# The fold of the second router into the down weights moved from the first mixture to the convolution stage, and the mixtures' weight splits moved behind reads and routing

**Trace summary.** The page is one execution under the profiler, slowest core; times in us unless marked ns, Lnnn a source line. Parts: engine busy times, 40 slices in busy tenths (PEclk is TensorE's granted clock), DMA queues, the critical chain, the costliest instruction groups (busy, mean ns, idle before and its releaser), DMA issues. The chain is left out here.

```text
span 1210.3 us, 27275 instructions
## 1 busy us (share of the span) xinstructions
PE 1117.2 (92%) x8549; PEld 1093.5 (90%) x8550; DVE 636.3 (53%) x1896; ACT 450.2 (37%) x847; POOL 461.7 (38%) x576
## 2 busy tenths in 40 slices
PE   6988974899999999999919999999999999999997
PEld 6877873899999999999919999999999999999997
DVE  3777763466666656656734444444444444444444
ACT  3343331443434444344414333333333333333333
POOL 3777774332323333233323333333333333333334
PEclk9889775999999999999969999999999999999999
DMA  6455445433333342442243111111111111111111
GB/s 159 125 155 151 129 122 166 139 85 112 86 102 109 85 124 70 121 119 59 59 122 107 43 40 41 45 41 40 40 40 40 40 40 43 40 41 43 40 40 28
DMA packets 85580, 97.91 MB, mean 81 GB/s; under 512 B 26738, under 2 KB 76230, under 8 KB 85554
## 3 DMA queue, kind: packets, MB, share of 16 engines
q1 hardware_dynamic: 68362, 67.04, 21.4%
q0 software_dynamic: 15072, 28.47, 7.0%
q10 hardware_dynamic: 2120, 2.09, 0.5%
HBM read 65.79 MB, written 33.54 MB: 82 GB/s over the span
## 5 line engine op out<-in xcount | busy, mean ns | idle before, releaser
L884 PE MATMUL p_h<-xt,w_up 128*128 128x256 f32 x3600 | 461.9, 286 | 15.8 <-ACT xt L956 10.0
L884 PEld LDWEIGHTS p_h<-xt,w_up 128*128 128x128 f32 x3600 | 449.9, 191 | 20.6 <-ACT xt L956 12.3
L897 PE MATMUL p_y<-w_dn,hid_hi 128*128 128x384 f32 (+1 forms) x1440 | 443.1, 369 | 0.0
L977 ACT ACTIVATE hid_hi<-p_h 128x512 fp32r<-128x512 f32 x360 | 214.7, 597 | 512.0 <-PE p_h L884 509.0
L1075 DVE SCALAR_TENSOR_TENSOR hid_lo<-p_h,hid_hi 128x512 fp32r<-128x512 f32 x360 | 247.6, 691 | 206.9 <-ACT hid_hi L977 206.4
L893 PE MATMUL p_y<-w_dn,hid_lo 128*128 128x192 f32 (+1 forms) x1440 | 350.9, 254 | 0.0
L893 PEld LDWEIGHTS p_y<-w_dn,hid_lo 128*128 128x128 f32 x1440 | 273.8, 191 | 0.0
L897 PEld LDWEIGHTS p_y<-w_dn,hid_hi 128*128 128x128 f32 x1440 | 270.5, 188 | 0.7
L831 POOL DMA_INDIRECT out<-y_out,idx x114 | 112.2, 984 | 244.0 <-DVE y_out L1068 223.5
L824 POOL TENSOR_TENSOR split<-ahead,split 128x256 fp32r<-128x256 f32 x94 | 64.2, 683 | 300.7 <-ACT split L960 300.5
L1061 DVE TENSOR_SCALAR y_lo<-p_y,kept 128x192 f32<-128x192 f32 x114 | 42.3, 413 | 184.2 <-PE p_y L897 184.2
(11 more groups left out here) (190 smaller groups left out, 1137.5 us busy)
## 6 DMA issues: line engine op xcount, KB each, us to landing
ahead<-buckets SPq DMA_DIRECT2D x94, 202.0 KB, 2.4
x_in<-in_x SPq DMA_DIRECT2D x16, 672.0 KB
stage<-in_w SPq DMA_DIRECT2D x11, 768.0 KB
kept<-buckets SPq DMA_DIRECT2D x33, 202.0 KB, 2.7
stage<-in_w SPq DMA_DIRECT2D x11, 512.0 KB
stage<-in_w SPq DMA_DIRECT2D x22, 256.0 KB
x_in<-in_w_t SPq DMA_DIRECT2D x9, 512.0 KB, 7.4
x_in<-in_w_t SPq DMA_DIRECT2D x9, 256.0 KB, 8.8
```

The costliest lines, as they stand in the source:

```text
L884: mm = nc.tensor.matmul(o, w_up[:, slot, w, f * P:(f + 1) * P], xt[:, a * UNIT:(a + 1) * UNIT], start=(m == 0), stop=(m == len(terms) - 1))
L897: mm = nc.tensor.matmul(p_y[:, t, 0:2 * COLS], hid_hi[:, f, c], w_dn[:, slot, f, :, 0:COLS], start=(f == 0), stop=(f == FT - 1))
L977: nc.scalar.activation(hid_hi[:, 2 * b:2 * b + 2, :], p_h[:, b % HB, :].rearrange("p (f c) -> p f c", f=2), ACT.Relu).then_inc(hi_done, 1)
```

**Timings so far.**

- time, median of 3: 1229.87 us
- profiled execution: 1211.97 us, span 1210.3 us
- PE busy: 1117.2 us (92%)
- DVE, ACT, POOL busy: 636.3, 450.2, 461.7 us
- mean granted TensorE clock: 0.949
- convolution stage, with the change to the next: 0 to about 209 us
- first mixture: about 209 to 612 us
- second mixture: about 638 to 1210 us
- scatters of the convolution stage: x128, 122.2 us busy, 955 ns each

**Task.**

```python
# x (4, 3584, 192): causal 7-tap convolution, softmax of the taps, one set of taps for each of 8 heads
out = np.einsum('hk,bskhg->bshg', w, x_unf)
x = out.reshape(14336, 192)

# first mixture: 8 experts, D = 192, F = 1024; only tokens with x @ w_skip > 0
e_idx = argmax(xc @ w_gate); gate_w = softmax(...)[e_idx]
y[mask] = gate_w[mask, None] * (np.maximum(xc[mask] @ w1[e], 0.0) @ w2[e])
x = xc + y            # the other tokens pass through

# second mixture: all tokens, 8 experts, a bias for the modality on the logits
e_idx = argmax(x @ w_gate + modality_bias[modality_id])
out[mask] = gate_w[mask, None] * (np.maximum(x[mask] @ w1[e], 0.0) @ w2[e])
```

**Patch.** The fold of expert e now runs in the convolution stage, half of it (4 f) in each step, in the bank of the ranks; the turned weights get two tiles of their own, loaded in every second step ahead of the x tile. Results wait in `w_fold` for all experts, and GpSimd copies one expert's into the down weights' tile with the other splits. In a step, the ranks move behind the second convolution, VectorE's lo parts of x before the destinations, and ScalarE's exp before the reads of the convolution. In both mixtures' first units the weight splits now stand behind the work of the unit itself on each engine: on ScalarE behind the read of the transposed rows and the split of the rows, on VectorE behind the route, on GpSimd behind the split of the rows and the send.

```diff
-        w2_turned = x_in[:, :, :, :].rearrange("p s t d -> p (s t d)")[:, 0:2 * F].rearrange("p (c f) -> p c f", c=2)
...
+        w2_turned = [sb(f"w2_turned{i}", [P, 2, F]) for i in range(2)]
+        w_fold = sb("w_fold", [P, E, FT, 2, E], F32R)
...
-        def load_turned(sp, e):
+        def load_turned(sp, e, half):
+
+            if not (isinstance(e, int) and e < 2):
+                sp.wait_ge(fold_ready, e - 1)
+                passed(sp)
             src = w2_t[bass.ds(e, 1), :, :] if not isinstance(e, int) else w2_t[e:e + 1, :, :]
-            sp.dma_start(w2_turned[:, 0, :], src[0, 0:DA, :]).then_inc(turned_loaded, 16)
-            sp.dma_start(w2_turned[0:DB, 1, :], src[0, DA:D, :]).then_inc(turned_loaded, 16)
-
-        def fold(pe, bank, f):
-
-            o, c = bank[:, f * E:(f + 1) * E], slice(f * P, (f + 1) * P)
-            nc.tensor.matmul(o, w2_turned[:, 0, c], gates[:, 0, 1 + E:NL], start=True, stop=False)
-            mm = nc.tensor.matmul(o, w2_turned[0:DB, 1, c], gates[0:DB, 1, 1 + E:NL], start=False, stop=True)
-            if f == FT - 1:
+            sp.dma_start(w2_turned[half][:, 0, :], src[0, 0:DA, :]).then_inc(turned_loaded[half], 16)
+            sp.dma_start(w2_turned[half][0:DB, 1, :], src[0, DA:D, :]).then_inc(turned_loaded[half], 16)
+
+        def fold(pe, bank, e, half, part):
+
+            if part == 0:
+                pe.wait_ge(turned_loaded[half], (e // 2 + 1) * 32 if isinstance(e, int) else (e - half) * 16 + 32)
+            for f in range(part * FT // 2, (part + 1) * FT // 2):
+                o, c = bank[:, f * E:(f + 1) * E], slice(f * P, (f + 1) * P)
+                nc.tensor.matmul(o, w2_turned[half][:, 0, c], gates[:, 0, 1 + E:NL], start=True, stop=False)
+                mm = nc.tensor.matmul(o, w2_turned[half][0:DB, 1, c], gates[0:DB, 1, 1 + E:NL], start=False, stop=True)
+            if part == 1:
                 mm.then_inc(fold_ready, 1)
 
-        def fold_hi(act, bank, slot, nth):
-            act.wait_ge(fold_ready, nth)
-            nc.scalar.activation(w_dn[:, slot, :, 0, D:D + E], bank[:, 0:FT * E].rearrange("p (f j) -> p f j", j=E),
-                                 ACT.Copy).then_inc(fold_hi_done, 1)
-
-        def fold_lo(dve, bank, slot, nth):
-            dve.wait_ge(fold_hi_done, nth)
-            nc.vector.tensor_tensor(w_dn[:, slot, :, 1, D:D + E], bank[:, 0:FT * E].rearrange("p (f j) -> p f j", j=E),
-                                    w_dn[:, slot, :, 0, D:D + E].bitcast(F32), ALU.subtract).then_inc(fold_lo_done, 1)
+        def folded(e, lo):
+            at = slice(e, e + 1) if isinstance(e, int) else bass.ds(e, 1)
+            return w_fold[:, at, :, lo, :].rearrange("p o f j -> p (o f) j")
+
+        def fold_hi(act, bank, e):
+            act.wait_ge(fold_ready, e + 1)
+            nc.scalar.activation(folded(e, 0), bank[:, 0:FT * E].rearrange("p (f j) -> p f j", j=E), ACT.Copy).then_inc(fold_hi_done, 1)
+
+        def fold_lo(dve, bank, e):
+            dve.wait_ge(fold_hi_done, e + 1)
+            nc.vector.tensor_tensor(folded(e, 1), bank[:, 0:FT * E].rearrange("p (f j) -> p f j", j=E), folded(e, 0).bitcast(F32),
+                                    ALU.subtract).then_inc(fold_lo_done, 1)
+
+        def put_fold(pool, slot, e):
+            at = slice(e, e + 1) if isinstance(e, int) else bass.ds(e, 1)
+            nc.gpsimd.tensor_copy(w_dn[:, slot, :, :, D:D + E], w_fold[:, at, :, :, :].rearrange("p o f h j -> p (o f) h j").bitcast(F32))\
+              .then_inc(fold_put, 1)
...
+            p_fold = p_rank[:, 256:256 + FT * E]
+
+            def folding(i, b, k):
+                h = i - 1
+                e = h // 2 if isinstance(i, int) else b * 2 + (k - 1) // 2
+                return e, ((k - 1) // 2) % 2, (k + 1) % 2
...
+                        if k % 2 == 0 and not (isinstance(i, int) and i == 0):
+                            load_turned(sp, i // 2 if isinstance(i, int) else b * 2 + k // 2, (k // 2) % 2)
...
+                    load_turned(sp, 0, 0)
                     load_weights(sp, 0)
...
-                    sp.wait_ge(conv_ready, NG * 4)
-                    load_turned(sp, 0)
                     write_tails(sp, 0, range(0, E, 2), tails_sp[0])
...
                     steps(pool, scatter)
+                    pool.wait_ge(fold_lo_done, 1)
+                    put_fold(pool, 0, 0)
...
+                        if k % 2 == 1 and not (isinstance(i, int) and i < 1):
+                            pe.wait_ge(fold_lo_done, i // 2 + 1 if isinstance(i, int) else b * 2 + (1 if k == 1 else 0))
...
                         conv(i, b, k, 0)
-                        if not static or i >= 2:
-                            ranks(i - 2, b, (k - 2) % GB)
                         if not static or i >= 1:
                             transpose(i - 1, b, (k - 1) % GB, 0)
                             transpose(i - 1, b, (k - 1) % GB, 1)
                         conv(i, b, k, 1)
+                        if not static or i >= 2:
+                            ranks(i - 2, b, (k - 2) % GB)
                         if not static or i >= 1:
                             logits(i - 1, b, (k - 1) % GB)
+                            if not static or i >= 2:
+                                pe.wait_ge(dest_done, i - 1)
+                            e, half, part = folding(i, b, k)
+                            fold(pe, p_fold, e, half, part)
                         conv(i, b, k, 2)
                         conv(i, b, k, 3)
 
                     steps(pe, step)
-                    ranks(NG - 2, B - 1, GB - 2)
                     transpose(NG - 1, B - 1, GB - 1, 0)
                     transpose(NG - 1, B - 1, GB - 1, 1)
+                    ranks(NG - 2, B - 1, GB - 2)
                     logits(NG - 1, B - 1, GB - 1)
+                    pe.wait_ge(dest_done, NG - 1)
+                    fold(pe, p_fold, E - 1, 1, 1)
                     ranks(NG - 1, B - 1, GB - 1)
-                    pe.wait_ge(conv_read, NG * 4)
-                    pe.wait_ge(turned_loaded, 32)
-                    for f in range(FT):
...
                             hi_xt(i - 1, b, (k - 1) % GB, 0)
                             hi_xt(i - 1, b, (k - 1) % GB, 1)
+                            exps(i - 1, b, (k - 1) % GB)
                         for v in range(4):
                             read_conv(i, b, k, v)
-                        if not static or i >= 1:
-                            exps(i - 1, b, (k - 1) % GB)
+                            if v == 1 and k % 2 == 0 and not (static and i == 0):
+                                fold_hi(act, p_fold, folding(i, b, k)[0])
...
+                            lo_xt(i - 1, b, (k - 1) % GB, 0)
+                            lo_xt(i - 1, b, (k - 1) % GB, 1)
                         if not static or i >= 2:
                             dest(i - 2, b, (k - 2) % GB)
                         if not static or i >= 1:
-                            lo_xt(i - 1, b, (k - 1) % GB, 0)
-                            lo_xt(i - 1, b, (k - 1) % GB, 1)
                             route(i - 1, b, (k - 1) % GB)
+                            if k % 2 == 0:
+                                fold_lo(dve, p_fold, folding(i, b, k)[0])
...
                         def unit(g, n, k, slot, first):
+                            split_rows(g + 2)
+                            if not last:
+                                send(g)
                             if first:
                                 pool.wait_ge(h_ready, g * NB + 1)
                                 passed(pool)
@@ -846,9 +874,8 @@
                                     pool.wait_ge(w_hi, (n + 1) * HI_PIECES + (q + 1))
                                     passed(pool)
                                     split_lo(pool, nc.gpsimd, 1 - slot, q, w_lo2)
-                            split_rows(g + 2)
-                            if not last:
-                                send(g)
+                                if not last:
+                                    put_fold(pool, 1 - slot, pool.value_load(seg_turned[0:1, bass.ds(k + 1, 1)], min_val=0, max_val=E - 1))
...
-                                pe.wait_ge(fold_lo_done, n + 1)
+                                pe.wait_ge(fold_put, n + 1)
 
                         def unit(g, n, k, slot, first):
 
-                            folds = first and not last
                             pe.wait_ge(xt_read, g + 1)
                             for f in range(FT):
                                 if f % 2 == 0 and f // 2 >= HB:
@@ -926,20 +952,13 @@
                                 mm = up(f, slot)
                                 if f % 2:
                                     mm.then_inc(h_ready, 1)
-                                if folds and f >= FT // 2:
-                                    if f == FT // 2:
-                                        pe.wait_ge(turned_loaded, (n + 2) * 32)
-                                        pe.wait_ge(y_read, g + 1)
```

(65 more changed lines are left out.)

**Estimate beforehand.** TensorE was taken to bound the first mixture and, after the change, the convolution stage. First mixture -50, convolution steps +14 and later start +5 gave -31 us, so 1199 us, between 1181 and 1217 us in 8 cases of 10.

**Outcome.** The edit cost 5.4% of the run time.

The changed kernel takes 1295.92 us, median of 10 runs (1287.7 to 1304.76), against 1230.17 us (1222.25 to 1236.17) of the kernel before beside it: a ratio of 1.0541, 95% interval 1.0496 to 1.0586. It is 66 us slower. The first mixture is steadier, 425.2 to 427.1 us in four kernels.

What follows compares the result with a forecast made beforehand.

Steps and rivals of the forecast that it cites:

- A step of the convolution stage: Convolution stage: TensorE becomes the limit instead of GpSimd's scatters; 10.8 to 11 us a step, +14 us over 15 steps.
- half a fold at full clock: Convolution stage, TensorE: half a fold a step adds 4 x 0.64 = 2.6 us.
- the moved ranks: Convolution stage: ranks behind the second head pair no longer wait for the picks, giving back over 1 us a step.
- strongest case for the other side: Convolution stage: TensorE stays at its lower clock, steps 13.5 us, kernel about 1240 us; slower by over 1% given 0.03.
- The start: Convolution stage: first turned weights ahead of first weights and third x tile start the scatters some 5 us later.
- The fold's 41 us: First mixture, TensorE: the 64 f of the eight experts' folds leave, saving about 41 us.
- the waits' 9 us: First mixture: reads ahead of ScalarE's splits save 9 us of TensorE's waits for transposed rows.
- The second mixture: Second mixture: has no such waits for transposed rows, so nothing is counted there.
- The fold at the stage's end: End of the convolution stage: this fold was hidden under the last scatters, so its removal returns nothing.

**Why the prediction was wrong.**

The prediction was 1199 us, 31 us faster; the kernel took 1295.92 us, 66 us slower. The main cause has two parts. In the convolution stage the fold on TensorE and a chain over ScalarE's exp, both brought by the change, lie beside each other, and either of them alone keeps the step at 13.6 to 14.3 us instead of 10: with only the exp put back behind the reads, or only the fold left out, the kernel took 1295 and 1293 us, with both 1250.85. In the first mixture the late weight splits hold back SyncE's loads of the next unit's rows: with only SyncE's waits for the splits and its weight loads moved behind the loads of these rows the mixture fell from 425 to 363 us and the kernel to 1227.16 us.

- **A step of the convolution stage was put at 10.8 to 11 us; it took 14.8** (13.6 and 14.2 in two more kernels with the same stage). The sum added half a fold at full clock, 2.6 us, to a TensorE that stood at 9.1 busy of 10, took off over 1 us for the moved ranks and called the result the limit. But TensorE ran at 0.67 of full clock in the mean. At the lower clock, 0.50, the same f takes 1.04 instead of 0.61 us, and a pair of the convolution's matmuls of 168 columns takes 0.88 instead of 0.52 us. The prediction's strongest case for the other side named just this, with steps of 13.5 us, and put it at about 1240 us, 0.8% slower; to anything slower by over 1% it gave a chance of 0.03. The window before already showed a clock of 0.84 with TensorE nearly full; a price at full clock was not the right one.
- **The new order of the step was counted as a gain of over 1 us a step; it hid a cost as large as the fold's.** The prediction looked at the moved ranks alone, and too kindly: the matmuls of the kernel before waited 8.3 us for the picks from 30 to 205 us, half a microsecond a step. The diff also puts ScalarE's exp in front of its reads of the convolution. The exp waits for the routing of this step, the third head pair waits for the reads, and the next transposes wait for that pair: one ring through TensorE, VectorE and ScalarE, where before the convolution went on beside the routing. With the fold left out TensorE waited 36 us for ScalarE's reads and the kernel still took 1293 us.
- **The start was put at 5 us later; it was 7** (first scatter at 41.45 instead of 34.41 us). The size was near, but by luck: the reason given was the turned weights ahead of the first weights and the third x tile, and TensorE waited only 0.5 us for an x tile there. In the timelines ScalarE starts its first weight splits at 32.46 instead of 28.48 us, directly behind its reads, which stand behind the exp, and not behind a load; GpSimd's own end at 38.2 instead of 34.3 us. The row numbers are ready at 40.4 instead of 30.9 us, since VectorE now computes them behind the lo parts of the next tiles, for which it waits 6.99 us. This is read from the two timelines and was not tried alone.
- **The fold's 41 us and the waits' 9 us in the first mixture were put at -50; the mixture became 17 us longer.** The sum of the two was about right, once SyncE's order is mended: the mixture is then 363.2 us against 408.5, so 45 us less; how much of it is the fold's was not separated. What was missed is a user of the splits outside the computing engines. SyncE waits for the last split and then has the next unit's rows behind it. VectorE splits before its destinations, GpSimd waits for those before it sends, and starts its own splits of 3.9 us after sending, so the last split moved by 6 us (from 12.3 to 18.3 us after the load of kept, by the issue of the weights), and the next rows were asked for 21.7 instead of 17.5 us after the load of kept. Nobody else minded: with the loads in the other order the splits were as late, and the up matmuls waited 2.7 instead of 50.6 us for hid_lo. The prediction priced what TensorE got rid of and never followed who waits for the splits' end.
- **The second mixture was put at no difference.** The rest of the span, with the handover before it, went from 599.5 to 602.5 us: nearly so.
- **The fold at the stage's end was put at nothing.** It stood under the last scatters, and no run tells against that; it was not tried alone.

What stays open: in the profiles the convolution stage with neither the fold nor the moved exp is still 18.6 us longer than before, of which up to 18 us can be the short profiled execution of the kernel before. 6.1 us are the later first scatter. TensorE waits 9.9 us for x tiles, 3.8 of them before that scatter; the turned weights of 768 KB ahead of every second x tile are the likely cause, and SyncE's new wait for an earlier fold in front of them is another candidate. At the stage's end the ranks wait 4.4 us, last for VectorE's lo part of the fold's results, which the change put behind the route. The share of each, of VectorE's new order and of the clock was not separated.

**What to carry to other kernels.**

Before work is moved behind other work on an engine, list who waits for its end, the queue that issues the loads among them: a wait in SyncE's order also delays every load written behind it, and here 4 us of lateness in asking for the next rows, with four transfers in front of them, gave TensorE waits of up to 7.2 us. Where work is put into a stage, look at all edges of the new order and not only at the busy time: a short ScalarE instruction with a long wait in front of it makes everything behind it wait as well. And where taking away one suspect changes nothing, take away the others together with it before it is acquitted; here two costs hid each other, and single removals showed 1 and 3 us of 45. Last, a stage price worked out at the upper clock is only as good as the clock that the stage will have.

**What the runs showed of the hardware that was not expected.**

TensorE's clock went from its upper to its lower level in the middle of work. In the changed kernel TensorE was busy 1.00 in every window of 1 us from 33 to 51 us, and the granted clock was 0.50 up to 38 us, 1.00 from 39 to 42, 0.50 from 43 to 49, and 1.00 again from 50. Three of these windows; behind the length stand the busy us of TensorE and of its weight loads, VectorE, ScalarE and GpSimd, then the granted clock:

```profile
41.00:42.00 1.00, 1.00 (x9) 0.96 (x8) 0.64 (x3) 0.00 (x0) 0.55 (x1) 1.00 0.00 0
42.00:43.00 1.00, 1.00 (x6) 0.93 (x6) 0.93 (x5) 0.00 (x0) 0.69 (x2) 0.60 0.00 0
43.00:44.00 1.00, 1.00 (x6) 0.95 (x5) 0.90 (x4) 0.61 (x3) 0.82 (x1) 0.50 0.33 98
```

From 60 to 180 us it was 0.67 with TensorE busy 98%, while in the kernel before, from 60 to 160 us, it was 0.87 with 88%. In the second mixture of the kernel before, also full (559.6 of 560 us), it is 1.00. The Trainium skill, page "TensorE: Matmul & The Clock Gate", section "HAM oscillation — how this bites in real kernels", ties such swings to idle gaps of TensorE between bursts of matmuls; this trace doesn't agree, since no gap stands before the fall at 42 us, and what brings it about stays open. It isn't the fold alone: with the fold left out the clock was 0.70, and with the exp put back as well 0.76, no higher than in one execution of the stage with the fold (0.76).

A small VectorE instruction stretched beside GpSimd's splits. From VectorE's timeline of the changed kernel:

```profile
462.58 2.13 DVE L1031 TENSOR_SCALAR valid<-rows 128x2 f32<-128x2 f32 x1
464.63 0.15 DVE L1032 TENSOR_SCALAR skipped<-rows 128x2 f32<-128x2 f32 x1
```

The first ran while GpSimd split the down weights (460.77 to 464.68) and took 2.13 us; the like instruction after it took 0.15. In the first mixture this happened beside each of GpSimd's eight split groups, 2.12 to 2.16 us each time, with the end at that of the splits; the other 26 executions of the same instruction took 0.16 or 0.17 us, and in the kernel before, where it doesn't meet the splits, none of its 34 took longer. What holds it up wasn't tried.
